# Attention output kept in token order, values written by head, and attention loads issued two slots earlier

**Profiler page.** How to read it: one execution, slowest core, us unless ns; L and a number is a source line. 1 busy time by engine, 2 the same in 40 slices (tenths; PEclk the granted TensorE clock), 3 DMA queues, 4 the chain that set the end, 5 groups by cost and what they waited for, 6 DMA issues and landing times.

```text
span 883.9 us, 12339 instructions
## 1 busy us (share of the span) xinstructions
PE 855.5 (97%) x4352; PEld 697.1 (79%) x4352; DVE 475.7 (54%) x868; ACT 351.7 (40%) x921; POOL 466.4 (53%) x384
## 2 busy tenths in 40 slices
PE   7899999999999999999999999999999999999998
PEld 3565787788778878787788888888888888888887
DVE  1567457466652566557634675566548842136530
ACT  2675344345432453455424453555334420012212
POOL 3555566666644567666654676666623433324220
PEclk9999999999999999999999999999999999999999
DMA  9673544444434344444353444444422222222001
GB/s 247 179 203 93 193 106 123 123 127 139 120 114 131 84 123 123 125 144 127 111 149 86 118 131 140 136 122 122 142 85 60 60 72 59 74 60 57 16 19 55
DMA packets 59004, 99.37 MB, mean 112 GB/s; under 512 B 8768, under 2 KB 19008, under 8 KB 58944
## 3 DMA queue, kind: packets, MB, share of 16 engines
q1 hardware_dynamic: 54528, 93.87, 37.4%
q10 hardware_dynamic: 4416, 4.72, 1.5%
HBM read 91.75 MB, written 6.82 MB: 112 GB/s over the span
## 4 chain that ended last, share of the span: by engine, by line
PE 56%; DMA 17%; POOL 17%; ACT 4%; SPq 4%; issue 2%; DVE 0%; POOLq 0%; ACTq 0%
PE unit_ps L890 39%; DMA qk_raw<-attn_qk 17%; PE unit_ps L849 5%; POOL w_lo L399 5%; POOL k_lo L416 5%; PE score_ps L913 5%; POOL qk_hi L410 4%; ACT qk_hi L621 4%; POOL v_lo L404 3%; PE turn_ps L913 2%; PE o_ps L913 2%; SPq L303 2%; SPq L313 1%; PE o_ps L836 1%; PE score_ps L814 1%
## 5 line engine op out<-in xcount | busy, mean ns | idle before, releaser
L399 POOL TENSOR_TENSOR w_lo<-w_raw,w_hi 128x512 fp32r<-128x512 f32 x224 | 321.5, 1445 | 235.3 <-DVE w_hi L463 228.9
L890 PE MATMUL unit_ps<-x_hi,w_hi 128*128 128x512 f32 x512 | 205.7, 402 | 0.0
L890 PE MATMUL unit_ps<-x_lo,w_hi 128*128 128x512 f32 x512 | 203.7, 398 | 0.0
L890 PE MATMUL unit_ps<-x_hi,w_lo 128*128 128x512 f32 x512 | 203.2, 397 | 0.0
L890 PE MATMUL unit_ps<-g_hi,w_hi 128*128 128x512 f32 x384 | 152.0, 396 | 0.0
L890 PE MATMUL unit_ps<-g_lo,w_hi 128*128 128x512 f32 x384 | 150.3, 391 | 0.0
L890 PE MATMUL unit_ps<-g_hi,w_lo 128*128 128x512 f32 x384 | 149.7, 390 | 0.0
L463 DVE CAST w_hi<-w_raw 128x512 fp32r<-128x512 f32 x218 | 121.7, 570 | 44.0 <-PE unit_ps L890 20.6
L416 POOL TENSOR_TENSOR k_lo<-qk_raw,qk_hi 128x448 fp32r<-128x448 f32 x48 | 57.1, 1190 | 139.3 <-ACT qk_hi L621 139.3
L890 PEld LDWEIGHTS unit_ps<-x_hi,w_lo 128*128 128x128 f32 x512 | 97.7, 191 | 22.8
L890 PEld LDWEIGHTS unit_ps<-x_hi,w_hi 128*128 128x128 f32 x512 | 97.6, 191 | 20.2 <-issue 0.2
(11 more groups left out here) (106 smaller groups left out, 1266.9 us busy)
## 6 DMA issues: line engine op xcount, KB each, us to landing
w_raw<-w SPq DMA_DIRECT2D x80, 256.0 KB, 3.5
qk_raw<-attn_qk SPq DMA_DIRECT2D x96, 208.0 KB, 3.8
w_raw<-w_in SPq DMA_DIRECT2D x64, 256.0 KB, 2.8
w_raw<-w_out SPq DMA_DIRECT2D x64, 256.0 KB, 2.7
w_raw<-w_c SPq DMA_DIRECT2D x32, 256.0 KB, 3.4
v_raw<-attn_v SPq DMA_DIRECT2D x48, 128.0 KB, 3.7
out_t<-tmp ACTq DMA_DIRECT2D x16, 256.0 KB, 2.0
m_raw<-w_last SPq DMA_DIRECT2D x8, 256.0 KB, 6.6
```

The costliest lines, as they stand in the source:

```text
L399: pool.tensor_tensor(w_lo[:, slot, :], w_raw[:, raw_slot, :], w_hi[:, slot, :].bitcast(F32), ALU.subtract).then_inc(w_lo_made, 1)
L890: last = pe.matmul(unit_ps[u % BANKS][:], w[:, s % RING, cols], main_part(m, k) if stage == "h" else m[:, k0 + k, :], start=first and k == ...
```

**Old kernel.**

| what | value |
|---|---|
| time, median of 3 runs | 882.81 us (881.07 to 886.75) |
| the profiled execution, its time | 885.93 us |
| its span | 883.9 us |
| TensorE (PE) busy | 855.5 us, 97% |
| TensorE weight loads (PEld) busy | 697.1 us, 79% |
| VectorE (DVE) busy | 475.7 us, 54% |
| ScalarE (ACT) busy | 351.7 us, 40% |
| GpSimd (POOL) busy | 466.4 us, 53% |
| granted TensorE clock, mean | 0.996 |
| HBM traffic | 98.57 MB, 112 GB/s |

**Computes.**

```python
scores = scale * np.matmul(q, k.transpose(0, 1, 3, 2))
# heads 0-3: rel in [0, 32); heads 4-7: rel in [0, 128) and rel % 4 == 0
attn = softmax(where(mask, scores, -1e9))
x = (attn @ v).transpose(0, 2, 1, 3).reshape(2304, 512)
h = x @ w_in                          # 512 -> 2048
x = np.maximum(0.01 * h, h) @ w_out   # 2048 -> 512
a, b = x @ w1, x @ w2                 # 512 -> 1024 each
return ((a * b) @ w3) @ w_last        # 1024 -> 512
```

**Change tried.** x and the columns of all layers are in token order. The main part is the first 512 tokens, contiguous. The heads 4 to 7 are scattered into that order when ScalarE and VectorE move them out of PSUM, in one or two pieces by residue. The values matmuls write PSUM by head, so that the two halves of a head's 192 queries are adjacent. The copies of the output and of the rest no longer permute. The loads of q, k and v of a group are issued at the loop step of the group's slot, and not two steps after it.

```diff
-MAIN_RUN = P
-MAIN = DILATION * MAIN_RUN
-REST_RUN = RUN - MAIN_RUN
-REST = B * DILATION * REST_RUN
+MAIN = 4 * P
+REST = B * (S - MAIN)
...
                 for n in range(B * SLOTS):
-                    for b, g in groups_at(0, n - 2):
+                    for b, g in groups_at(0, n):
                         load_qk(b, g)
                         load_v(b, g)
...
-        def x_piece(x, e, g):
+        def x_pieces(x, e, g):
 
             c, m = g // SEGS, g % SEGS
             rows = slice(64 * e, 64 * e + 64)
-            o = o_ps[rows, 0:4 * TQ].rearrange("p (j e i) -> p j e i", j=2, e=2)[:, :, e, :]
-            if 2 * c >= H // 2:
-                return o, x[rows, c, SEG * m:SEG * m + SEG].rearrange("p (j i) -> p j i", j=2)
-            per = SEG // DILATION
-            return (o.rearrange("p j (i r) -> p r j i", r=DILATION),
-                    x[rows, c, :].rearrange("p (r n) -> p r n", r=DILATION)[:, :, per * m:per * m + per].rearrange(
-                        "p r (j i) -> p r j i", j=2))
+            product = o_ps[rows, SEG * e:SEG * e + SEG]
+            if 2 * c < H // 2:
+                return [(product, x[rows, c, SEG * m:SEG * m + SEG])]
+            by_run = x[rows, c, :].rearrange("p (n r) -> p r n", r=DILATION)
+            pieces = []
+            for r in range(SEG * m // RUN, (SEG * m + SEG - 1) // RUN + 1):
+                q0, q1 = max(SEG * m, RUN * r), min(SEG * m + SEG, RUN * r + RUN)
+                pieces.append((product[:, q0 - SEG * m:q1 - SEG * m], by_run[:, r, q0 - RUN * r:q1 - RUN * r]))
+            return pieces
...
                 for e in range(2):
-                    (product, low), (_, high) = x_piece(x_lo, e, g), x_piece(x_hi, e, g)
-                    last = dve.tensor_tensor(low, product, high.bitcast(F32), ALU.subtract)
+                    for (product, low), (_, high) in zip(x_pieces(x_lo, e, g), x_pieces(x_hi, e, g)):
+                        last = dve.tensor_tensor(low, product, high.bitcast(F32), ALU.subtract)
...
                 for e in range(2):
-                    product, high = x_piece(x_hi, e, g)
-                    last = copy(high, product)
+                    for product, high in x_pieces(x_hi, e, g):
+                        last = copy(high, product)
...
-                    copy(rest[:, :, per * b:per * b + per].rearrange("p k (r n) -> p k r n", r=DILATION),
-                         x.bitcast(F32).rearrange("p k (r n) -> p k r n", r=DILATION)[:, :, :, MAIN_RUN:]).then_inc(
-                             rest_x_made, 1)
+                    copy(rest[:, :, per * b:per * b + per], x[:, :, MAIN:].bitcast(F32)).then_inc(rest_x_made, 1)
...
-                    copy(t.rearrange("p (n r) -> p r n", r=DILATION),
-                         ps.rearrange("p (r n) -> p r n", r=DILATION)).then_inc(out_copied, 1)
+                    copy(t, ps).then_inc(out_copied, 1)
...
                 for j in range(2):
-                    dst = o_ps[:, 2 * j * TQ:2 * (j + 1) * TQ]
+                    dst = o_ps[:, 0:4 * TQ].rearrange("p (e j i) -> p j e i", e=2, j=2)[:, j]
...
-            def main_part(x, k):
-                return x[:, k, :].rearrange("p (r n) -> p r n", r=DILATION)[:, :, 0:MAIN_RUN]
...
                         last = pe.matmul(unit_ps[u % BANKS][:], w[:, s % RING, cols],
-                                         main_part(m, k) if stage == "h" else m[:, k0 + k, :],
+                                         m[:, k0 + k, 0:MAIN],
```

More of the change, by code:

```diff
@@ L729, in rest_evacuate @@
                     act.wait_ge(rest_c_lo_made, CF - TMP + i + 1)
-                    copy(t.rearrange("p (b n r) -> p b r n", b=B, r=DILATION),
-                         ps.rearrange("p (b r n) -> p b r n", b=B, r=DILATION)).then_inc(rest_copied, 1)
+                    copy(t, ps).then_inc(rest_copied, 1)
                     act.wait_ge(rest_copied, i + 1)
```

**After the run.** Change in run time: -3.5%.

| | before | after |
|---|---|---|
| time, median | 884.78 us (4 runs, 881.07 to 889.26) | 854.46 us (4 runs, 854.05 to 856.38) |
| ratio | | 0.9654, 95% interval 0.9616 to 0.9692 |
| span of the profiled execution | 883.9 us | 854.3 us |
| TensorE busy | 855.5 us | 839.3 us |
| granted clock, mean | 0.996 | 0.998 |

A forecast was written before the change was run, and what follows sets the result against it. The prediction took TensorE to bound the kernel, busy 855.5 of 883.9 us. Its sum: 883 - 13 (pauses) - 10 (first-layer stream) + 1 (values matmuls) + 0.5 (extra pieces for dilated heads), about 861 us, range 854 to 871.

The forecast's parts named there:

- the first term: TensorE's pauses for the low part of q: loads issued two slots earlier take 13 of 14.9 us off, leaving 2 us.
- The second term: TensorE's stream in the first layer: a contiguous moving operand saves 0.16 us in each of 64 slots, 10 us off.
- the way in which the forecast could have failed: First layer: the 0.16 us comes from neighbours' traffic, and pauses return as other attention waits; about 885 us.

**Why the forecast held, and where its sum was off.**

**The main cause is the earlier issue of the q, k and v loads.** With this edit alone the kernel took 862.3 us beside 885.7 us, a ratio of 0.975 (0.971 to 0.979): 23.5 us by the medians and 20.3 us by the spans of the profiled executions, of the 30.3 and 29.6 us that the whole change brought. Before, the first scores of a group often stood waiting for the low part of q, and behind it for the transfer. In these waits the weight loads of TensorE stood 21.1 us in 30 pauses; with the earlier loads it is 3.2 us in 4. This was forecast as the first term, and it is right that the issue came too late.

The forecast took a pause for the lateness of a single transfer. The trace shows more: in the middle stages the late issue had closed a loop that does not contain TensorE. GpSimd's low parts of a group and of a block of weights let SyncE issue the loads of the next group; the transfer, ScalarE's high part and GpSimd's low parts followed, and GpSimd could release the next issue. One turn took 10.4 us (median), three slots of TensorE with a group's attention take 10.0 us. Issued one slot earlier, the transfers landed 5.3 us before ScalarE began on them, with two slots 7.4 us, and they were no faster than before (4.5 and 4.9 us on average, 4.8 us before). So an earlier issue ended nearly all pauses at once, and one slot was enough: with it the changed kernel took 856.2 us, on a chip where the kernel before took 880.2 us.

**The size of that term was too small.** The forecast took the 14.9 us that the trace calls idle before TensorE's matmuls, left 2 us, and took off 13 us. The runs show about 20 us: idle time and transposes up to the next scores fell from 35.8 to 15.6 us with the loads alone. The mis-sized step is "the idle time is the cost of the pauses". A matmul's end is modelled and lies past the start of the next one in a dense stream (0.39 us shown, 0.23 us between starts). Scores that do not wait start 0.28 us after the transposes; those that wait start 0.49 us after them plus the idle time shown. So each pause hides about 0.2 us, and the shortest are not shown at all. About 30 of the 33 groups waited, and the hidden part, the transposes' 20.9 us less 14.9 us, is 6.0 us of the 7 us that were missing; the idle time itself fell by 14.2 us and not by 13 us. The waits of the weight loads, 21.1 us, showed nearly the whole price before the change.

The Trainium skill says in "TensorE: Matmul & The Clock Gate", "Step-by-step: what each phase is for", that the drain of one matmul overlaps the fill of the next and that an isolated one can't hide it. The trace agrees in kind: about 0.21 us more at each pause. The Trainium skill, "TensorE: Matmul & The Clock Gate", "Single matmul latency", adds 398 cycles to the columns of a lone bf16 matmul at the full clock; at 2.4 GHz these are 0.17 us, an estimate near it.

**The second term was right, and slightly too large.** The forecast was 10 us from 64 slots x 0.16 us, for an operand of 512 contiguous columns in place of four runs of 128 with gaps. The stream of the first layer went from 239.3 to 228.1 ns per matmul, over 768 matmuls 8.6 us. The difference lies in the last batch: in the first three a slot's twelve matmuls went from 2.88 to 2.72 us, but in the last one, where twelve matmuls of 256 columns follow in every slot, from 2.82 to 2.75 us, so that its 16 slots gave 1.2 us and not 2.6 us. That it is the operand and not the traffic beside it, the way in which the forecast could have failed, is shown by two runs. With the contiguous operand alone in the old kernel it was 228 ns. With the four gapped runs put back into the changed kernel it was 239 ns, and the time was 864.5 us where the contiguous operand gave 856.2 us on the same chip, with the loads one slot earlier in place of two.

**The two parts help one another.** While the loads were late, the whole layout brought only 5.2 us (880.6 beside 885.7 us, ratio 0.9936, 0.9907 to 0.9965), and the contiguous operand alone 5.0 us, though both shortened the first layer by 8.7 to 8.8 us. In their traces the weight loads waited 28.4 and 26.2 us, against 21.1 us. So part of the gain went into longer pauses. Counted from the first slot of the first batch on, the two traces are only 0.9 and 4.5 us shorter than that of before. The loop says what can bring this about: while TensorE waits for it, it sets the pace of the groups, and any time that a transfer takes longer is added. In these two traces the transfers took 4.94 and 4.89 us on average, before 4.79 us; over 33 groups that is 5 and 3 us, an estimate. Why they took longer stays open. The kernel with late loads also varied by 11 us from run to run (880.6 to 891.8), so this share of 3 to 4 us is the least certain number here.

**The costs that were added came where the forecast saw none.** The forecast added 1 us for values matmuls that write two runs of 96 into PSUM, and 0.5 us for the extra pieces of x in the dilated heads, since ScalarE and VectorE have idle time. The values matmuls stayed 0.11 us apart (median), so the first price is not seen. ScalarE's busy time did not grow (351.7 and 351.0 us): the 16 copies of the output, no longer permuted, fell from 1.1 to 0.6 us each and paid for the 48 more pieces of x. The pieces cost VectorE 13 us of work (33.9 to 47.0 us). With the layout alone this is hardly seen, but with the early loads, which also made VectorE slower, TensorE waits for it. The weight loads of the values matmuls wait 5.4 us for VectorE's low part of the probabilities, against 2.0 us with the loads alone and 2.7 us with the layout alone, and the two middle stages of batch 1 take 108.4 us where the loads alone give 107.4 us. That is about 3 us in three batches. Idle time over the whole kernel did not keep VectorE off the path in these stages: in the third it is busy for 46.7 of 54.1 us.

The terms with their measured sizes, between the two profiled executions: 19.4 us less for the pauses and 8.6 us for the stream; about 2.4 us more at the values matmuls; 1.8 us less for the product of the last weights, which no part of the change touches; and 1.7 us less because the execution of before had one more stretch of 3.4 us at a granted clock of 0.50 in the layers (from 251.6 us), an estimate. With 0.5 us in small parts these are the 29.6 us. The stretch before the first layer scatters: it ended between 87.1 and 92.8 us in the traces of these kernels. The forecast of 861 us was 6.5 us too high; the largest part of that is the price of the pauses.

**What to carry to other kernels.**

Read the price of a pause of TensorE from the waits of its weight loads, or from the distance between starts with and without the wait, and not from the idle time before the matmul. Here the first was 21.1, 28.4 and 26.2 us in the three kernels with late loads, where idle time and transposes lay 20.9, 28.7 and 26.4 us above the 14.9 us of transposes without a wait; the idle time alone was 14.9, 22.4 and 20.5 us. When a transfer decides when a busy engine goes on, follow the chain to the next transfer: if it closes without the busy engine, a small lead in the issue opens it. Issue one unit of work earlier and look whether the wait is gone before going further: here one slot did nearly what two did (856.2 and 854.5 us, on two chips). Price a gapped moving operand by the distance between starts in its own stage, since the averages of a group mix stages, and remove late transfers first, so that a faster stream is not spent on waiting for them.

**What had not been expected of the hardware.**

**The price of a gapped operand does not follow the number of its runs.** In steady stretches twelve matmuls took 2.72 us with 512 contiguous fp32r columns, 2.88 us with four runs of 128 at a stride of 144, and 2.80 us with eight runs of 64 at a stride of 72: 13 ns more per matmul for four runs, 7 ns for eight. What sets it is open. A PSUM output in two runs of 96 in place of one of 192 cost nothing that can be seen.

**VectorE became slower through the earlier loads, and alone this cost nothing.** Its busy time rose from 475.7 to 510.3 us with the loads alone, and to 523.0 us with the layout. Of the 34.6 us, 21.6 us are one instruction, the scaling of the probabilities from SBUF to SBUF (34.2 to 55.8 us). With the loads alone TensorE did not wait for it longer than before (2.0 and 2.1 us at the values matmuls); together with the layout it did, 5.4 us, and VectorE has 8% of the chain that ended last, where it had 0%. The scaling before:

```profile
L491 DVE TENSOR_TENSOR probs<-probs,stats 96x512 f32<-96x512 f32 x48 | 34.2, 712 | 1.6
```

After:

```profile
L491 DVE TENSOR_TENSOR probs<-probs,stats 96x512 f32<-96x512 f32 x48 | 57.3, 1193 | 1.6
```

The timeline of after shows which instructions it meets:

```profile
145.52 1.01 POOL L408 TENSOR_TENSOR qk_hi<-qk_raw,qk_hi 64x384 fp32r<-64x384 f32 x1
145.71 1.37 DVE L491 TENSOR_TENSOR probs<-probs,stats 96x512 f32<-96x512 f32 x1
146.60 1.06 POOL L402 TENSOR_TENSOR v_lo<-v_raw,v_hi 128x256 fp32r<-128x256 f32 x1
```

GpSimd's work on q no longer waits for the transfer and now falls on this instruction, which took 0.69 us in the same place before and 1.37 us here. The rest of the trace says the same: where no instruction of GpSimd ran beside the scaling it took 0.69 us, before (39 of 48) and after (5 of 48); in the other 43 of after it took 1.25 us on average. The subtraction from PSUM (128x384, one input in SBUF) kept its 548 ns, the maximum over the masked scores (one input, in SBUF) its 682 ns. The Trainium skill, "SBUF — State Buffer", "Who interferes with whom", says that VectorE and GpSimd share one pair of ports as an exclusive lock, and that a VectorE instruction with two inputs in SBUF contends with a GpSimd instruction that reads SBUF. The trace agrees: the scaling has two inputs in SBUF, and so has the low part of the products, which went from 0.92 to 1.18 us. But a small addition with one input in SBUF (96x4) grew as well, from 0.23 to 0.38 us, which a rule for two inputs does not cover. No run here took GpSimd's work away, so it is shown that the longer times go with the overlap, and the ports as their cause are argued.
